# Low halves placed among later score masks, 1e-9 kept beside the sums, a hint on TensorE's loop, and start masks mostly by VectorE

**Trace summary.** One profiled execution on the slowest core, in us unless ns is written; L12 is line 12 of the kernel. 1 busy time (PEld: TensorE's weight loads), 2 busy tenths in 40 slices (PEclk: granted clock), 3 DMA queues, 4 the chain that ended last, 5 costly groups with the idle time before them and its releaser, 6 DMA issues.

```text
span 709.8 us, 12450 instructions
## 1 busy us (share of the span) xinstructions
PE 696.9 (98%) x4976; PEld 623.0 (88%) x4976; DVE 318.8 (45%) x790; ACT 280.0 (39%) x563; POOL 119.5 (17%) x137
## 2 busy tenths in 40 slices
PE   8999999999999999999999999999999999999995
PEld 7888878888788887888889889999999999999984
DVE  6899845422313423124656164625344352625310
ACT  4777734322222223122632162535344444535310
POOL 4178000000000040000604211011110203021122
PEclk9999999999999999999999999999999999999999
DMA  8899309930000030004515809091735638181133
GB/s 252 255 326 294 116 8 367 388 110 1 0 1 1 0 122 1 0 1 150 194 46 217 245 9 316 5 306 24 270 66 191 145 93 232 47 286 25 24 40 47
DMA packets 40099, 92.63 MB, mean 130 GB/s; under 512 B 6762, under 2 KB 7018, under 8 KB 40042
## 3 DMA queue, kind: packets, MB, share of 16 engines
q1 hardware_dynamic: 33368, 78.21, 32.3%
q0 software_dynamic: 6528, 13.66, 9.5%
q10 hardware_dynamic: 146, 0.00, 0.0%
HBM read 67.03 MB, written 24.82 MB: 129 GB/s over the span
## 4 chain that ended last, share of the span: by engine, by line
PE 85%; ACT 7%; DVE 5%; issue 1%; POOL 1%; POOLq 0%; DVEq 0%
PE ps L1673 21%; PE ps L1480 18%; PE ps L1567 17%; PE ps L1706 15%; PE ps L1689 6%; ACT s_probs L687 4%; DVE s_probs L983 2%; PE ps L1659 2%; PE ps L1718 1%; ACT s_probsT L693 1%; PE ps L1575 1%; PE ps L1594 1%; PE ps L1588 1%; DVE s_inv L1016 1%; PE ps L1450 1%
## 5 line engine op out<-in xcount | busy, mean ns | idle before, releaser
L619 POOL DMA_INDIRECT out<-y_sb,meta_tok x32 | 52.2, 1631 | 262.7 <-ACT y_sb L856 143.0
L1208 DVE TENSOR_TENSOR w_lo<-w_raw,w_hi 128x2048 fp32r<-128x2048 f32 x36 | 82.5, 2291 | 27.1 <-ACT w_hi L794 27.0
L1269 DVE SCALAR_TENSOR_TENSOR hT_lo<-ps,hT_hi 128x416 fp32r<-128x416 f32 (+2 forms) x64 | 37.8, 592 | 118.2 <-ACT hT_hi L830 118.2
L993 DVE SCALAR_TENSOR_TENSOR g_sb<-ps,g_sb 128x512 f32<-128x512 f32 x48 | 33.2, 692 | 119.5 <-ACT g_sb L707 119.2
L707 ACT ACTIVATE g_sb<-ps 128x512 f32<-128x512 f32 x48 | 28.7, 597 | 142.1 <-PE ps L1480 140.7
L1567 PE MATMUL ps<-w_hi,gT_hi 128*128 128x512 f32 x184 | 72.5, 394 | 0.5 <-DVE gT_lo L1005 0.3
L1567 PE MATMUL ps<-w_lo,gT_hi 128*128 128x512 f32 x184 | 72.5, 394 | 0.0
L1567 PE MATMUL ps<-w_hi,gT_lo 128*128 128x512 f32 x184 | 71.5, 389 | 0.0
L1706 PE MATMUL ps<-hT_hi,w_hi 128*128 128x416 f32 x192 | 69.5, 362 | 0.0
L830 ACT ACTIVATE hT_hi<-ps 128x416 fp32r<-128x416 f32 (+2 forms) x64 | 33.1, 517 | 92.0 <-PE ps L1673 91.9
L794 ACT ACTIVATE w_hi<-w_raw 128x2048 fp32r<-128x2048 f32 x36 | 68.9, 1915 | 0.0
(11 more groups left out here) (188 smaller groups left out, 1223.7 us busy)
## 6 DMA issues: line engine op xcount, KB each, us to landing
w_raw<-w SPq DMA_DIRECT2D x32, 1024.0 KB, 9.3
v_sb<-v SPq DMA_DIRECT2D x8, 832.0 KB, 5.1
expert_rows<-pad_rows SPq DMA_DIRECT2D x24, 262.0 KB, 8.5
xg<-expert_rows SPq DMA_DIRECT2D x24, 212.9 KB
w_raw<-w_in SPq DMA_DIRECT2D x4, 1024.0 KB, 8.9
w_raw<-w_out SPq DMA_DIRECT2D x4, 1024.0 KB, 9.4
out<-pad_rows SPq DMA_DIRECT2D x16, 256.0 KB, 9.2
vt_sb<-v_tail SPq DMA_DIRECT2D x8, 480.0 KB, 7.0
```

The lines of the kernel that those rows point to most:

```text
L619: pool.indirect_dma_start(out=out, out_offset=bass.IndirectOffsetOnAxis(ap=meta_tok[0:rows, s, t:t + 1], axis=0), in_=y_sb[0:rows, n % 2, ...
L993: dve.scalar_tensor_tensor(g_sb[:, b, :], ps[:, l1_bank(f, first), :], 0.0, g_sb[:, b, :], ALU.max, ALU.mult)\
L1208: dve.tensor_tensor(piece(w_lo, s, i), piece(w_raw, s, i), piece(w_hi, s, i).bitcast(F32), ALU.subtract).then_inc(ready, 1)
L1269: dve.scalar_tensor_tensor(hT_lo[:, fs[0]:fs[-1] + 1, cols], ps[:, H_BANKS[i % 3], 0:len(fs) * n].rearrange("p (f s) -> p f s", s=n), 0.0, ...
```

**Old kernel.**

| | before |
|---|---|
| median of 3 runs | 710.6 us (710.16 to 712.47) |
| profiled execution | 711.62 us, span 709.8 us |
| attention's part of the chain of waits | up to 97.3 us |
| TensorE busy in the span | 696.9 us (98%) |
| VectorE, ScalarE, GpSimd busy | 318.8, 280.0, 119.5 us |
| TensorE's granted clock, mean | 0.995 |

**Computes.**

```python
# attention: q, k, v are 2 x 8 heads x 768 x 64
scores = q @ k.T / sqrt(64)
keep = (key < n_sink) | ((rel >= 0) & (rel < window))
scores = where(keep, scores, -1e9); scores -= max(scores)
a = exp(scores)
a = a / (sum(a) + 1e-9)
x = (a @ v).reshape(1536, 512)
# dense MLP
x = square(relu(x @ w_in)) @ w_out          # 512 -> 2048 -> 512
# experts: router picks 2 of 8 for each token
out[token] += weight * (relu(x @ w1[e]) @ w2[e])
```

**Patch.** There are four parts. VectorE fills rel_t and key_t with the value for "masked", GpSimd writes only the columns that differ (near_done goes up in two steps), VectorE copies part of them, and the bias of each of the three mask variants is made by itself, the third behind the first batch's mask. The constant 1e-9 moves from a tile of its own to a column beside each sum, so that the addition becomes a reduction over two columns. In the rounds of the batches from the third on, the low half comes one round later, behind the first of the four units of the next round's mask. TensorE's loop over batches has a hint on its branch back.

```diff
-        s_min, s_sum, s_inv = (short_mem.place("s_" + n, [P, BUFS, 4], F32) for n in ["min", "sum", "inv"])
-        eps = short_mem.place("eps", [P, 4], F32)
+        s_min, s_inv = (short_mem.place("s_" + n, [P, BUFS, 4], F32) for n in ["min", "inv"])
+
+        s_sum = short_mem.place("s_sum", [P, BUFS, 4, 2], F32)
...
+            pool.wait_ge(far_set, 2)
+            pool.wait_ge(ident_done, 1)
+            for rows in (lower, upper):
+
+                pool.iota(rel_t[rows, 1, 0:WIN], [[-1, WIN]], base=P, channel_multiplier=1,
                           allow_small_or_imprecise_dtypes=True).then_inc(near_steps, 1)
-                pool.iota(key_t[rows, :, 0:WIN], [[P, 3], [1, WIN]], base=h * HQ - P, channel_multiplier=0,
-                          allow_small_or_imprecise_dtypes=True).then_inc(near_steps, 1)
-                pool.wait_ge(near_steps, 3 + 6 * h + 2)
-                pool.affine_select(out=rel_t[rows, :, 0:WIN], in_=rel_t[rows, :, 0:WIN], compare_op=ALU.is_ge, fill=FAR, base=P,
-                                   pattern=[[0, 2], [-1, WIN]], channel_multiplier=1).then_inc(near_steps, 1)
-                pool.affine_select(out=key_t[rows, 0, 0:WIN], in_=key_t[rows, 0, 0:WIN], compare_op=ALU.is_ge, fill=FAR,
-                                   base=h * HQ - P, pattern=[[1, WIN]], channel_multiplier=0).then_inc(near_steps, 1)
-                pool.wait_ge(near_steps, 3 + 6 * h + 4)
-                pool.affine_select(out=rel_t[rows, 0, 0:WIN], in_=rel_t[rows, 0, 0:WIN], compare_op=ALU.is_ge, fill=FAR,
-                                   base=h * HQ - P, pattern=[[1, WIN]], channel_multiplier=0).then_inc(near_steps, 1)
-                if h == 0:
-                    pool.memset(key_t[lower, 1, WIN:], FAR).then_inc(near_steps, 1)
-                    pool.wait_ge(near_steps, 3 + 6)
-            pool.wait_ge(near_steps, 3 + 6 + 5)
-            pool.sem_inc(near_done, 2)
+            pool.wait_ge(near_steps, 2)
+            for rows in (lower, upper):
+                pool.affine_select(out=rel_t[rows, 1, 0:WIN], in_=rel_t[rows, 1, 0:WIN], compare_op=ALU.is_ge, fill=FAR, base=P,
+                                   pattern=[[-1, WIN]], channel_multiplier=1).then_inc(near_steps, 1)
+            pool.wait_ge(near_steps, 4)
+            pool.sem_inc(near_done, 1)
+            for v, starts in ((0, (P, HQ)), (1, (0, WIN))):
+
+                for rows, at in zip((lower, upper), starts):
+                    pool.iota(key_t[rows, v, at:at + SINKS], [[1, SINKS]], base=0, channel_multiplier=0,
+                              allow_small_or_imprecise_dtypes=True).then_inc(near_steps, 1)
+                pool.wait_ge(near_steps, 6 + 2 * v)
+            pool.iota(key_t[:, 2, WIN:], [[1, SINKS]], base=0, channel_multiplier=0,
+                      allow_small_or_imprecise_dtypes=True).then_inc(near_steps, 1)
+            pool.wait_ge(near_steps, 9)
...
-                                   accum_out=s_sum[:, buf, u:u + 1]).then_inc(s_exp, 1)
+                                   accum_out=s_sum[:, buf, u, 0:1]).then_inc(s_exp, 1)
...
-            then(dve.memset(eps[:, :], 1e-9))
+            then(dve.memset(s_sum[:, :, :, 1:2], 1e-9))
+            dve.memset(key_t[:, :, :], FAR).then_inc(far_set, 1)
+            dve.memset(rel_t[:, :, :], FAR).then_inc(far_set, 1)
...
+            dve.wait_ge(near_done, 1)
+            lower, upper = slice(0, HQ), slice(HQ, P)
+            dve.wait_ge(far_set, 2)
+            then(dve.tensor_copy(rel_t[lower, 0, P:WIN], rel_t[lower, 1, P:WIN]))
+            then(dve.tensor_copy(rel_t[upper, 0, HQ:WIN], rel_t[upper, 1, HQ:WIN]))
+            then(dve.tensor_scalar(near[:, :, :], rel_t[:, :, :], window_f, MASKED, ALU.is_ge, ALU.mult))
             dve.wait_ge(near_done, 2)
-            then(dve.tensor_scalar(near[:, :, :], rel_t[:, :, :], window_f, MASKED, ALU.is_ge, ALU.mult))
-            then(dve.tensor_scalar(sink[:, :, :], key_t[:, :, :], n_sink_f, MASKED, ALU.is_ge, ALU.mult))
-            then(dve.tensor_tensor(bias[:, 0, :], sink[:, 0, :], near[:, 0, :], ALU.max))
-            then(dve.tensor_tensor(bias[:, 1:3, :], sink[:, 1:3, :], near[:, 1:2, :].to_broadcast([P, 2, COLS]), ALU.max))
-
-            def s_mask(n):
+
+            def bias_of(v):
+
+                then(dve.tensor_scalar(sink[:, v, :], key_t[:, v, :], n_sink_f, MASKED, ALU.is_ge, ALU.mult))
+                then(dve.tensor_tensor(bias[:, v, :], sink[:, v, :], near[:, min(v, 1), :], ALU.max))
...
+            def s_mask(n, units=range(4)):
...
-                for u in range(4):
+                for u in units:
...
-                dve.tensor_tensor(s_inv[:, buf, :], s_sum[:, buf, :], eps[:, :], ALU.add).then_inc(s_added, 1)
+                dve.tensor_reduce(s_inv[:, buf, :], s_sum[:, buf, :, :], AX.X, ALU.add).then_inc(s_added, 1)
...
+            bias_of(0)
+            bias_of(1)
             with dve.If(short == 1):
                 s_mask(0)
+                bias_of(2)
                 s_mask(1)
                 s_copy_tail(0)
                 s_invert(0)
                 for n in range(BATCHES):
                     if n + 2 < BATCHES:
-                        s_mask(n + 2)
+                        s_mask(n + 2, range(1))
+                    if 2 <= n < BATCHES - 1:
+                        s_low(n - 2)
+                    if n + 2 < BATCHES:
+                        s_mask(n + 2, range(1, 4))
                     if n + 1 < BATCHES:
                         s_copy_tail(n + 1)
                         s_invert(n + 1)
                     s_norm(n)
                     if n == BATCHES - 1:
                         mlp_square(0, 0, True)
-                    if n >= 1:
+                    if n >= BATCHES - 2:
                         s_low(n - 1)
...
-                with pe.Fori(0, 3) as lap:
+                with nc.Fori(0, 3, engines=(pe.engine,), hint_back_edge=True) as lap:
```

More of the change, by code:

```diff
@@ L229, in build @@
         near_steps, near_done, attn_done = sem("near_steps"), sem("near_done"), sem("attn_done")
+        far_set = sem("far_set")
         ident_done = sem("ident_done")
```

**Predicted.** Attention rounds were taken as bound by a loop through VectorE and ScalarE, with TensorE bounding the kernel behind it. Gains of 1.1 + 3.0 + 0.5 + 0.3, or 4.9 us, gave 705.7 us, range 703.8 to 708.6.

**After the run.** The kernel now needs 1.0% more time.

The changed kernel takes 717.48 us (median of 7 runs, 715.21 to 720.83) against 710.6 us before: a ratio of 1.0100, 95% interval 1.0076 to 1.0125, so it is slower, by 5.4 to 8.9 us. The forecast of 705.7 us was on the wrong side.

A forecast was written before the change was run, and what follows sets the result against it.

The forecast's parts named there:

- the hint's gain of 0.3 us: On the way back of TensorE's loop over batches: the hint saves perhaps another 0.3 us.
- the other terms: The sum's terms besides the hint: start 1.1 us, rounds 3.0 us, additions to the sums 0.5 us.
- The largest term of the sum: In attention rounds, masking one unit first gains TensorE's 0.15 us standstill before the transposes; some 20 rounds give 3.0 us.
- just meet: In a round, the low half, now 0.3 us behind the mask, is still in time for the turn needing it.
- The strongest way to be slower: Low half, waiting for xT_hi, holds up three masks; ScalarE starves, 20 rounds grow 0.2 us each: 713.5 us; slower 0.05.
- The start: At the kernel's beginning, VectorE's first score mask moves from 9.42 to about 8.3 us, gaining 1.1 us.
- The sums: Addition to the sums, long while GpSimd splits weights: the one-input reduction may save 0.5 us in all.

**Why the prediction was wrong.**

**The main cause: the hint on TensorE's loop.** The forecast gave it a gain of 0.3 us. Put alone on the kernel before, it made the kernel slower by a ratio of 1.0074 (1.0048 to 1.0101), some 5 us of the whole change's 7; the change without it stood at 1.0033 in place of 1.0100. The hint names the way back as where the branch at the loop's end goes. The loop runs three laps and so returns twice, and in the kernel before these returns cost nothing: the rounds that contain them took 3.33 and 3.62 us, their neighbours 3.32 to 3.60, except one of 3.96 with the first lap's stop (see the start, below). So there was nothing to gain. The third time the loop is left. In each of the three profiled kernels with the hint, TensorE then stops for 2.58 to 2.70 us three matmuls into the first batch behind the loop; in none of the five without it does it. The profile calls this "issue": no semaphore is waited for. In the changed kernel the round with the stop took 6.73 us instead of 3.37, and with the hint alone 8.10, as the granted clock fell to 0.56 behind the stop.

The DMA records of the traces show what ends the stop: a load of code. Queue 8 moves nothing but instructions, 16384 bytes at a time. DMA queues in the stretch from 35 to 82 us (packets, MB, share of 16 engines), kernel before:

```profile
q14 instruction: 3, 0.02, 0.2%
q8 instruction: 1, 0.02, 0.1%
```

and the changed kernel, which has no load on queue 8 there:

```profile
q14 instruction: 4, 0.03, 0.2%
```

In all five kernels without the hint one such load starts near the end of the first lap, at 40.33 to 42.15 us. In the three with the hint it is missing, none comes for the rest of the loop, and the next one runs behind the loop, from 86.04 to 87.26 us in the changed kernel, 83.34 to 84.41 with the low half put back and 84.21 to 85.13 with the hint alone. The stop ends 1.28 to 1.41 us after that load. So the hint keeps away a load that otherwise comes long before it is needed. By what means it does so, no row shows, and that queue 8 serves TensorE is read from these times alone. The Trainium skill, "Runtime: NRT & Kernel Launch", section "Instruction fetch mechanics", says that a taken branch whose target isn't at hand forces a load of code. Here the taken branches showed no stop, and with the hint the way out of the loop did.

The step that failed is a term of the sum, the hint's gain of 0.3 us, that was set without a row under it. The timeline before had half of the answer in the distances between scores around the returns: no stop, no gain, and therefore only a risk. It is not the only term that failed: without the hint the change still gained nothing (1.0033), where the other terms had promised 4.6 us. Put alone, the hint costs a ratio of 1.0074 and the low half 1.0018, and masks and sums together come to 1.0011, within the noise; this adds up to 7.3 us, where the whole change lost 7.1.

**The place of the low half.** The largest term of the sum, 3.0 us, failed too: some 20 rounds were each to lose the 0.15 us in which TensorE stood still before the transposes, and the low half was to "just meet" the turn which needs it. That pause is gone. But it was not in 20 rounds: six of the rounds before took 3.32 to 3.33 us and had none. And the low half comes too late. In the changed kernel the first unit's mask starts 0.25 us after TensorE goes over from the scores to the transposes (75.83 to 76.08), not at once; then come 0.30 us until the low half starts, 0.42 us of it, and 0.11 us until the turn. TensorE finishes its transposes sooner and waits 0.25 us. This closes a loop in TensorE's own order, and its parts are 0.25 + 0.30 + 0.53 us, 0.37 for the turn, 1.08 for the product with v and 1.00 for the scores, 3.53 us in sum, which is the measured round. Before, the round was 3.32 us where TensorE alone set it and 3.45 us where the loop through ScalarE and VectorE did. So 0.15 us gained became 0.08 lost. With this part alone on the kernel before, the ratio was 1.0018 (1.0002 to 1.0033), and the rounds were 3.53 us. That the new place makes the longer round is shown by this; that the wait at the turn is all of it is read from the rows only, for with the turn moved behind the product the wait was gone and the round still took 3.48 us.

**The strongest way to be slower** was named in the forecast as the low half holding up the other three masks until ScalarE starves, with rounds 0.2 us longer. The part was right, the mechanism and the size were not: ScalarE's wait ahead of its first exponential fell from 0.78 to 0.70 us, and it is TensorE that waits. And it was the smaller loss.

**The start.** The first mask was put at 8.3 us and began at 8.01. The gain of 1.41 us does not reach the end. The keys of the second pair of heads land at 15.1 us, which leaves 1.05 us. The rest is lost in the first lap, where every kernel of this study has a stop at the same place, the transposes of the fifth step. It ends between 34.75 and 35.99 us in all eight traces, whenever TensorE arrives: the two kernels that came first, near 32.9 us, stood 2.01 and 2.55 us, the two that came last, near 34.7 us, 0.90 and 0.77 us. It has no match in the later laps, where the same instructions run again. In the changed kernel the profile names ScalarE's exponentials as what ended it, but those that these transposes need were done by 32.7 us, and TensorE stood from 33.7 to 35.6. This stop too ends with a load of code: in all eight traces the stop ends 1.31 to 1.48 us after a load on queue 8 has come in, one that starts at 32.28 to 33.44 us while other transfers fill the DMA engines (their share was 1.02 during the changed kernel's stop). These loads come no sooner in the kernels with the new masks (33.09 to 33.44 us, and once 32.34) than in those without (32.28, 33.06 and 33.43), so a TensorE that arrives sooner waits longer. Why a load starts when it does is not shown. So with masks and sums alone the ratio was 1.0011 (0.9990 to 1.0033), no gain. How much of the 2.9 us that the changed kernel lost in this round belongs to the change is open: in the trace before, the load had come in at 33.36 us, in the one after at 34.28, and the hint alone, with the old masks, also had a stop of 1.74 us.

**The sums.** This step held: the addition, up to 1205 ns long while GpSimd split weights, became a reduction of 146 to 149 ns, and the four rounds of 3.59 to 3.62 us became 3.43 to 3.45, about 0.6 us against the 0.5 forecast.

**What to carry to other kernels.**

Before hinting a branch, look at the rounds on both sides of it: where the returns show no stop, a hint has nothing to gain, and in this kernel it cost where the loop is left. When TensorE stands still with no semaphore to wait for, look among the DMA queues for a load of instructions that ends just before it goes on. When work is moved behind another on one engine, follow who waits for the moved work, not only who is freed: a result that was ready in good time can become the last thing its reader waits for. And a start that is moved ahead is worth only as much as the transfers behind it let through.

**What the runs showed of the hardware.**

Code that is loaded late stops TensorE. All eleven such stops of these traces, eight in the first lap and three behind the loop, ended 1.28 to 1.48 us after a load of 16384 bytes on the instruction queue 8 had come in. The loop's later laps ran without a further load on that queue: in the kernel before none started between 40.33 and 82.69 us.

A stop of TensorE of about 2 us can cost more than itself. After stops of 1.81, 1.92 and 2.55 us in the first lap the granted clock fell to 0.55 to 0.60 for some 4 us, that is to the lower level of 1.2 GHz for most of that time, and transposes ran 0.21 us apart instead of 0.11; after stops of 0.63 to 0.90 us it did not fall. After 1.74 and 2.01 us it did not fall either, and after the stop of 2.58 to 2.70 us with the hint it fell in one of three profiled kernels, so the length of the stop alone does not decide it.
